# Subtracting in the rounded format beside the scan, and score matmuls that read Q in place

## The edit

`minus`, the negated identity, becomes a float32r tile that ScalarE makes out of `ident`, and the second matmul of a subtraction takes it with the high parts in float32r. The early pieces move from slots 2 to 8, 14 and 15 of a chunk to slots 4 to 12. The copies to `qx` go, with their buffer and its memset: the score matmuls take their moving operand out of Q itself, with a stride, and VectorE's next step on that half of Q waits for the score matmuls and not for the copy. The tables are set anew to it.

```diff
-PE_AT = {0: ["s1"], 3: ["s2"], 4: ["s3"], 6: ["s4"], 7: ["s5"], 9: ["s6"], 10: ["s7"],
+PE_AT = {0: ["s1"], 2: ["s2"], 3: ["s3"], 5: ["s4"], 6: ["s5"], 8: ["s6"], 9: ["s7"],
          11: ["t"], 12: ["z"], 14: ["x"]}
-ACT_AT = {0: ["k1"], 1: ["n1"], 2: ["x3"], 3: ["n2"], 4: ["k2", "x4"], 5: ["k3", "x5", "n3"], 6: ["x6"], 7: ["k4", "n4"],
-          8: ["x7", "k5"], 10: ["k6", "o"], 11: ["t"], 12: ["c"], 13: ["+x1"], 14: ["y", "s", "+k0"], 15: ["+x2"]}
-DVE_AT = {0: ["q1"], 1: ["k1", "m1"], 2: ["+n1"], 3: ["q2", "m2"],
-          4: ["k2", "q3", "+n2"], 5: ["m3", "k3", "q4"], 6: ["m4", "+n3"],
-          7: ["k4", "q5", "m5"], 8: ["k5", "q6", "+n4", "+u0", "+u1"], 9: ["m6", "+u2", "+u3", "+u4", "+u5"],
-          10: ["k6", "+d6", "+d5", "+d4", "+d3", "+d2"], 11: ["+d1", "+d0"],
-          12: ["+w"], 13: ["+m0", "s"], 14: ["+q0", "+k0", "y"]}
+ACT_AT = {0: ["n1"], 1: ["k1"], 2: ["n2"], 3: ["k2"], 4: ["k3", "n3"], 6: ["k4", "n4"], 7: ["k5"],
+          9: ["k6"], 10: ["o"], 11: ["t"], 12: ["c"], 14: ["y", "s", "+k0"]}
+DVE_AT = {1: ["q0", "k1", "m1", "+n1"], 2: ["q1", "k2", "m2"], 3: ["q2", "k3", "m3", "+n2"],
+          5: ["q3", "k4", "m4", "+n3"], 6: ["q4", "k5", "m5"], 7: ["+n4", "+u0"], 8: ["q5", "m6", "+u1"],
+          9: ["q6", "k6", "+u2", "+u3", "+u4", "+u5"], 10: ["+d6", "+d5", "+d4", "+d3", "+d2"],
+          11: ["+d1", "+d0"], 12: ["+w"], 13: ["+m0", "s"], 14: ["+k0", "y"]}
...
-EARLY_AT = [j for j in range(SL) if j % SLC not in (0, 1, 9, 10, 11, 12, 13)]
+EARLY_AT = [j for j in range(SL) if 4 <= j % SLC <= 12]
...
-        minus = sb("minus", [P, P])
+        minus = sb("minus", [P, P], F32R)
...
-        qx = sb("qx", [P, 2, 2, NP, C // 2])
...
-            for what in ("x1", "k0", "x2"):
-                attend(0, 0, what)
+            act.wait_ge(consts, CONSTS)
+            act.activation(minus[:], ident[:], ACT.Copy, scale=-1.0).then_inc(negated, 1)
+            attend(0, 0, "k0")
...
             def level_q(n, c, l):
...
-                dve.wait_ge(qx_rdy, n * 7 + l + 1)
+                dve.wait_ge(sc_done, n * 8 + l + 2)
                 dve.tensor_tensor(q, q, block_decay(c, l, 0), ALU.mult).then_inc(q_rdy, 1)
...
             def scores(n, b, c, s):
...
-                pe.wait_ge(qx_rdy, n * 7 + s)
+                pe.wait_ge(q_rdy, n * 8 + s)
...
-                                    x = qx[r, s % 2, pl, a, C // 4 * sh:C // 4 * sh + C // 4]
+                                    x = Q[r, c % 2, pl, a * C + 64 * sh:a * C + 64 * sh + 64]\
+                                        .rearrange("p (j two m) -> p j two m", two=2, m=m)[:, :, 1]
...
-                                    x = qx[r, s % 2, pl, a + sh]
+                                    x = Q[r, c % 2, pl, (a + sh) * C + 64:(a + sh) * C + 128]
...
             def subtract(j):
...
-                    mm = pe.matmul(rest(j)[:, half_], minus[:], halves_of(j)[:, half_, 0].bitcast(F32),
+                    mm = pe.matmul(rest(j)[:, half_], minus[:], halves_of(j)[:, half_, 0],
                                    start=False, stop=True)
```

More of the change, by code:

```diff
@@ L50 @@
 TINY = 2.0 ** -42
-CONSTS = 19
+CONSTS = 17
 EPS = 1e-6
@@ L151, in program @@
         consts = sem("consts")
+        negated = sem("negated")
         raw_ld = [sem(f"raw_ld{i}") for i in range(RW + RG // 2)]
@@ L174, in program @@
         t_step = sem("t_step")
-        qx_rdy = sem("qx_rdy")
         sc_done = sem("sc_done")
@@ L375, in _ @@
             pool.memset(masks[:], 1.0).then_inc(consts, 1)
[L376 to L379, removed]
+            pool.wait_ge(consts, 2)
             pool.affine_select(out=ident[:], in_=ident[:], compare_op=ALU.not_equal, fill=1.0,
@@ L387, in _ @@
                                    pattern=[[-2 * m, 64 // m], [0, m]], channel_multiplier=1).then_inc(consts, 1)
-                pool.wait_ge(consts, 6 + 2 * l)
+                pool.wait_ge(consts, 4 + 2 * l)
                 pool.affine_select(out=v, in_=v, compare_op=ALU.is_ge, fill=0.0, base=m - 1,
                                    pattern=[[2 * m, 64 // m], [0, m]], channel_multiplier=-1).then_inc(consts, 1)
-            pool.wait_ge(consts, 17)
+            pool.wait_ge(consts, 15)
             pool.tensor_tensor(own[:], ident[:, TOKENS[0]], ident[:, TOKENS[1]], ALU.add).then_inc(consts, 1)
@@ L468, in norm @@
                     act.activation(n_g[:], n_g[:], ACT.Copy, scale=-EPS, bias=1.0).then_inc(n_act, 1)
[L470 to L477, removed]
             def copy_k(n, c, l):
@@ L495, in attend @@
                 n = n_of(b, c)
-                if what[0] == "x":
-                    expand(n, (b, c), int(what[1]))
-                elif what[0] == "k":
+                if what[0] == "k":
                     copy_k(n, (b, c), int(what[1]))
@@ L608, in _ @@
             dve.memset(A[:], 0.0).then_inc(zeroed_v, 1)
-            dve.memset(qx[:], 0.0).then_inc(zeroed_v, 1)
-            dve.wait_ge(zeroed_v, 8)
+            dve.wait_ge(zeroed_v, 7)
             for hf in range(2):
                 dve.memset(heads[64 * hf:64 * hf + 64, hf:hf + 1], 1.0).then_inc(zeroed_v, 1)
-            dve.wait_ge(zeroed_v, 10)
+            dve.wait_ge(zeroed_v, 9)
             dve.memset(p_rec[:], 0.0).then_inc(zeroed, 1)
@@ L863, in _ @@
             for what in ("n1", "n2", "n3", "u0", "u1", "u2", "u3", "u4", "u5", "n4",
-                         "d6", "d5", "d4", "d3", "d2", "d1", "d0", "w", "m0", "k0", "q0"):
+                         "d6", "d5", "d4", "d3", "d2", "d1", "d0", "w", "m0", "k0"):
                 attend(0, 0, what)
@@ L883, in scores @@
                 pe.wait_ge(k_cpd, n * 7 + s - 1)
+                m = 1 << (s - 1)
                 for a in range(0, NP, 1 if s < LV else 2):
@@ L889, in scores @@
                                 if s < LV:
-                                    to = sc[o, hf, a * C:a * C + C // 4]
+                                    to = sc[o, hf, a * C:a * C + C // 4].rearrange("p (j m) -> p j m", m=m)
                                     w = K[r, s % 2, pl, a * C + 64 * sh:a * C + 64 * sh + 64]
-                                    x = qx[r, s % 2, pl, a, C // 4 * sh:C // 4 * sh + C // 4]
+                                    x = Q[r, c % 2, pl, a * C + 64 * sh:a * C + 64 * sh + 64]\
+                                        .rearrange("p (j two m) -> p j two m", two=2, m=m)[:, :, 1]
                                 else:
@@ L1023, in subtract @@
                 pe.wait_ge(w_hi, j + 1)
+                if j == 0:
+                    pe.wait_ge(negated, 1)
                 if j >= 2:
```

## The computation

```python
# attention: B, H, S, D = 4, 8, 768, 48
for t in range(S):
    new_re = ar * S_re - ai * S_im          # normalised decays of step t
    new_im = ar * S_im + ai * S_re
    S_re, S_im = new_re + k[t] (x) v[t], new_im
    y[t] = q[t] . S_re
# first MLP: 3072 tokens, 384 wide, E = 4 experts of 1024
out += p[:, e:e+1] * (relu(x @ w1[e]) @ w2[e])
# second MLP: 384 -> 2048 -> 384
h = x @ w_in; g = max(0.01 * h, h); out = g @ w_out
```

## The kernel as it stood

| what | us |
|---|---|
| median of three runs | 1731.07 |
| profiled execution | 1728.2 |
| its span | 1726.5 |
| TensorE matmul busy, whole span | 1631.1 |
| VectorE busy, whole span | 1127.4 |
| ScalarE busy, whole span | 770.5 |
| TensorE busy of the 43 us from 130 to 173 | 37.14 |
| VectorE busy of the same 43 us | 31.47 |
| TensorE busy of the 300 us from 700 to 1000 | 294.59 |

### Profiler output for the unedited kernel

One profiled execution on the slowest core, in us unless ns is written; L12 is line 12 of the kernel. 1 busy time (PEld: TensorE's weight loads), 2 busy tenths in 40 slices (PEclk: granted clock), 3 DMA queues, 4 the chain that ended last, 5 costly groups with the idle time before them and its releaser, 6 DMA issues.

```text
span 1726.5 us, 48694 instructions
## 1 busy us (share of the span) xinstructions
PE 1631.1 (94%) x20040; PEld 1531.1 (89%) x20040; DVE 1127.4 (65%) x2376; ACT 770.5 (45%) x1549; POOL 177.0 (10%) x238
## 2 busy tenths in 40 slices
PE   2888899999999999999999999999999999999999
PEld 1555788899999999999998999999999999999998
DVE  7677588786776686685785785775785775732221
ACT  3565545444444444444444445345445445332222
POOL 2110233220010010010010010110110110000000
PEclk9899899999999999999999999999999999999999
DMA  4697799888677767578667667578667777578866
GB/s 140 205 320 245 261 340 385 270 322 258 198 225 229 217 216 244 177 232 258 209 210 231 205 221 238 164 245 263 212 195 242 208 222 225 157 229 253 254 218 207
DMA packets 176218, 403.52 MB, mean 234 GB/s; under 512 B 31616, under 2 KB 65408, under 8 KB 176000
## 3 DMA queue, kind: packets, MB, share of 16 engines
q1 hardware_dynamic: 176000, 400.42, 72.2%
HBM read 357.88 MB, written 42.47 MB: 232 GB/s over the span
## 4 chain that ended last, share of the span: by engine, by line
PE 83%; DVE 3%; issue 2%; DMA 2%; SPq 0%; ACT 0%; DVEq 0%; ACTq 0%
PE ops L1015 34%; PE hps L1001 34%; PE sc L897 8%; PE yps L924 3%; DMA wb<-split 1%; DVE n_mw L644 1%; PE sc L973 1%; PE sc L910 1%; PE yps L950 1%; PE ops L1044 1%; PE yps L959 0%; DVE U L648 0%; DVE U L647 0%; DVE hid L861 0%; DMA wa<-split 0%
## 5 line engine op out<-in xcount | busy, mean ns | idle before, releaser
L1015 PE MATMUL ops<-wb,hid 128*128 128x384 f32 x3456 | 670.3, 340 | 8.7 <-DMA wb<-split 3.2
L1015 PEld LDWEIGHTS ops<-wb,hid 128*128 128x128 f32 x3456 | 594.8, 188 | 17.9 <-issue 6.9
L1001 PE MATMUL hps<-xt,wa 128*128 128x384 f32 x2304 | 444.3, 336 | 4.3 <-DMA wa<-split 3.3
L1001 PEld LDWEIGHTS hps<-xt,wa 128*128 128x128 f32 x2304 | 401.8, 188 | 6.3 <-DMA wa<-split 3.4
L861 DVE TENSOR_TENSOR hid<-act_t,hid 128x384 fp32r<-128x384 f32 x384 | 223.4, 582 | 255.8 <-ACT act_t L567 178.6
L567 ACT ACTIVATE hid<-hps 128x384 fp32r<-128x384 f32 x256 | 125.7, 491 | 473.3 <-PE hps L1001 473.3
L897 PEld LDWEIGHTS sc<-qx,K 64*64 64x64 f32 x9984 | 166.6, 138 | 78.0 <-issue 77.2
L1001 PE MATMUL hps<-x2t,wa 128*128 128x384 f32 x1152 | 218.2, 336 | 11.7 <-issue 11.7
L897 PE MATMUL sc<-qx,K 64*64 64x32 f32 (+1 forms) x9984 | 185.3, 223 | 31.3 <-ACT qx L476 20.4
L1001 PEld LDWEIGHTS hps<-x2t,wa 128*128 128x128 f32 x1152 | 200.3, 188 | 13.9 <-issue 13.6
L701 DVE TENSOR_TENSOR Q<-Q,T 128x512 f32<-128x512 f32 x168 | 115.7, 689 | 140.8 <-ACT qx L476 136.8
(11 more groups left out here) (109 smaller groups left out, 1319.8 us busy)
## 6 DMA issues: line engine op xcount, KB each, us to landing
wa<-split SPq DMA_DIRECT2D x384, 384.0 KB, 4.0
wb<-split SPq DMA_DIRECT2D x384, 384.0 KB, 3.8
split<-w_split SPq DMA_DIRECT2D x36, 768.0 KB, 6.5
ins<-heads_in SPq DMA_DIRECT2D x48, 512.0 KB, 7.0
split<-hid SPq DMA_DIRECT2D x12, 768.0 KB, 5.2
w_raw<-w SPq DMA_DIRECT2D x40, 192.0 KB, 6.0
act_t<-w SPq DMA_DIRECT2D x24, 192.0 KB, 5.4
vd<-values SPq DMA_DIRECT2D x24, 192.0 KB, 3.9
```

Of the source, the lines that this page charges most:

```text
L1001: mm = pe.matmul(hps[:, j % 2, 0:TB], w[:, a, k], x[:, c, k], start=(k + a + c == 0), stop=(k == KT_ - 1 and a == 1))
L1015: mm = pe.matmul(ops[:, t, 0:DM], hid[:, j % RH, a, t * C:(t + 1) * C], wb[:, j % RB, c], start=first and a + c == 0, stop=last and a == 1)
```

## Forecast, written ahead of the run

An alternation of engines was taken to bound the opening stage, TensorE's own work and waits the rest. Three chunks 18 us plus tail 8 less waits 10 gave 1715 us; likelier overlap, some 5 more, gave 1710 us, range 1694 to 1726.

## Measured

The edit saved 1.7% of the run time.

The kernel after takes 1699.87 us (median of four runs, 1698.0 to 1705.03) against 1729.64 us before: 0.9829 of the time, with a 95% interval of 0.9810 to 0.9847, thus about 30 us faster.

What follows compares the result with a forecast made beforehand.

Steps and rivals of the forecast that it cites:

- the direction: Whole kernel: the change makes it faster, chance 0.84; within 0.2% 0.07, slower 0.09.
- its sum: Whole kernel: 18 + 8 - 10, thus 16 us faster, near 1715 us; likelier overlap with the scan adds some 5: 1710 us.
- the opening stage: First three chunks, where weight pieces are split: removing the copy and moving subtractions beside the scan give about 18 us.
- The price of a rounded subtraction: Splitting of weight pieces: a subtraction with the rounded operand costs 0.17 us instead of 0.66 us, about 1 us per piece.
- The failed step: Opening stage: Q multiplications sat idle 21.3 us for the expanded copy of Q, which the change removes from the loop.
- the 25.6 us: Opening stage: idle time of the score matmuls, said to be mostly for the expanded copy of Q.
- the stretch given as 29 us: Third chunk, first score matmuls to its last: 29 us before, estimated to become 20 to 24 us.
- The tail: From the merge at 171 us to the weight load issued for 192 us: about 8 us less, as fewer pieces remain.
- The charge of 10 us for the later units: Seven later units: Q waits for the scores, about 1.5 us lost in each, 10 us more or less with small waits.

## Looking back

### Why the prediction was right about the direction, and where its sum was off

The forecast was 1710 us, with a range of 1694 to 1726 us; the measured 1699.87 us lies inside, 10 us below the likeliest value. That it lies inside is in part luck: the sum took 7 us too much off the opening stage and 19 us too little off the later units, and these two misses go opposite ways.

**The main cause.** Moving the early weight pieces beside VectorE's scan, alone, brought 15.2 us (1714.48 us); rounding the subtraction, alone, 14.9 us (1714.79 us); both without the in-place reading 30.7 us (1698.94 us), the whole gain of the kernel after (1699.87 us). Reading Q in place adds nothing measurable to it, and alone it made the kernel 6 us slower (1735.5 us). The opening stage shows the two parts at work: it ended at 172.0 us before, at 163.2 us with the slots alone, at 165.0 us with the rounding alone and at 152.9 us with both.

**They fit together.** The slots take the subtractions from between the score levels to where TensorE had idled behind VectorE; in float32 they overfill that place, so that TensorE comes last there (at the ends of the first three chunks it had waited 17.2 us in all for VectorE, and with the slots alone it waited not at all). The rounding makes them fit, a piece falling from 2.6 to 1.64 us.

**The price of a rounded subtraction was right.** It was forecast as 0.17 us, one of nine matmuls in 1.56 us, in place of 0.66 us, about 1 us per piece. The timeline shows halves of a piece 0.82 us apart, where two float32 matmuls took 1.3 us.

**The opening stage: right sign, wrong reason, mis-sized.** The forecast took 18 us off the three chunks, and credited the copy's removal with part of it. Measured are 10.9 us. Slots and rounding alone give 19.1 us; the copy's removal, with the tables set to it, takes 8.2 us back, and no run parts the removal from the tables. The failed step is that the copy stood in the way of the Q step. It did (VectorE waited 21.3 us for it), but mostly for where the pieces stood: from the second chunk on, the slots alone took that wait from 16.9 to 6.3 us, and with slots and rounding changed and the copy kept it was 7.3 us over the whole stage. In its place came 24.1 us of waiting for the score matmuls themselves, since Q can only be overwritten when they have read it. The copy was a buffer which let VectorE work ahead.

The forecast read two of its rows wrongly. Of the 25.6 us for which the score matmuls were said to sit idle mostly for the copy, 20.4 us lie before the first scores, and they are there in the kernel after too. And the stretch given as 29 us was one level short: the row at 154.67 us was the sixth level, and the seventh, at 158.51 us, ended a stretch of 33 us. For the 29 us 20 to 24 us were forecast, and 22.1 us came out (120.03 to 142.09 us), though a level took 3.8 to 4.1 us in the middle and not the 2 us of VectorE alone. But the rest of a chunk did not stay the same: from the sixth scores to the chunk's end 19.0 us passed in the third chunk where 17.4 us had passed, and the chunk's first scores came 2.1 us behind the end of the chunk before, where they had come after 1.0 us.

**The tail: right reason, over-sized.** About 8 us were forecast between the merge that closes the opening stage and the load of the first MLP weights, as fewer pieces stay there. That stretch fell from 20.9 to 15.4 us, thus by 5.5 us: the subtractions of two pieces, 175.85 to 183.44 us before, are gone from it. The whole chunk in which the MLPs begin became 10.4 us shorter (73.3 to 62.9 us); slots and rounding give 5.3 us of that (68.0 us), the reading in place the rest.

**The charge of 10 us for the later units was the largest error.** It supposed 1.5 us of waiting in each of seven units, where only one group of MLP matmuls stands between score levels. The wait exists, at that very place, but it is small. The kernel after's timeline in a third chunk (in brackets TensorE's idle time):

```profile
504.40 1.14 PE L884 MATMUL sc<-Q,K 64*64 64x32 f32 x64 [0.38 <-issue]
...
507.72 1.14 PE L884 MATMUL sc<-Q,K 64*64 64x32 f32 x64 [0.42 <-issue]
```

Twelve such waits sum to 4.8 us from the sixth attention chunk on, where the kernel before had 0.7 us. Against them, the reading in place saves elsewhere: from the opening stage's end to the end of the sixth chunk the kernel after takes 195.1 us and the one with the copy kept 203.8 us, and from there to the end they are level (1340.0 against 1340.9 us). Behind the chunk in which the MLPs begin, the kernel after is 9.0 us faster than before, where a loss of 10 us was forecast; slots and rounding alone give 4.5 us of the 9.0, the reading in place the other half. With the copy kept in the opening stage alone, the kernel took 1689.66 us, 0.9765 of before.

**What stays open.** With the reading in place and the new slots, putting float32 back into the subtraction cost nearly the whole gain (1730.34 us, 0.9985 of before). 15.4 us of that are the opening stage, where TensorE comes last again. Another 11.6 us come after the sixth chunk: five stops of TensorE in the middle of a group of matmuls, 6.6 us in all, and 4.6 us more of busy time, with the granted clock at 0.50 to 0.64 behind two of the stops. A packet of the instruction queue began 2.2 to 2.7 us before each of the four longest stops ended, but whether TensorE waited for it isn't shown.

### What to carry to other kernels

A copy that decouples a producer from the reader of its buffer can be cheap where both engines alternate, even if every row shows somebody waiting for it: ask what the producer would wait for next. Work moved beside a stretch in which its engine idles is worth its place only as far as it fits; making it shorter and moving it can be worth as much again as either alone. And one change may lose in one stage and gain in another, so compare a mark per stage before judging it as a whole.

### What the hardware showed that was not expected

The granted clock of TensorE fell in the opening stage just where score levels and VectorE alternate. The kernel after, in stretches (us, length, busy time and instructions of the engines, granted clock, DMA share and rate):

```profile
118.00:123.00 5.00, 3.17 (x73) 2.26 (x73) 3.53 (x7) 4.45 (x8) 0.00 (x0) 1.00 0.63 220
123.50:140.00 16.50, 10.54 (x262) 8.98 (x262) 11.15 (x20) 8.73 (x14) 0.23 (x1) 0.50 0.65 205
140.50:160.00 19.50, 19.10 (x267) 14.05 (x265) 17.07 (x49) 12.21 (x18) 2.48 (x7) 1.00 0.85 314
```

The kernel before, and the one with the slots and the rounding changed and the copy kept, had such a stretch too, but a shorter one:

```profile
122.50:132.00 9.50, 6.27 (x73) 4.25 (x74) 7.18 (x12) 6.45 (x11) 0.00 (x0) 0.50 0.35 96
...
121.00:131.00 10.00, 7.87 (x157) 6.05 (x158) 8.15 (x15) 9.10 (x16) 0.00 (x0) 0.50 0.79 237
```

In the kernel after the granted clock was 0.50 for 16.5 us, its level of 1.2 GHz, and the 64 score matmuls of a level took 1.93 us there instead of 1.14 us at 2.4 GHz. As the in-place Q step waits for the scores, the slow clock falls on the path of the level. The Trainium skill, "TensorE: Matmul & The Clock Gate", section "What's actually happening", says that the gate sets the rate by how busy the array has been of late; the rows agree, the low stretch in the kernel after having begun at the end of a wait of 2.2 us for VectorE and ended while the subtractions ran that start at 137 us.

Reading Q with a stride cost the score matmuls nothing: 64 of them take 1.14 us at full clock from the packed copy and from Q, at the first level, which takes every second element, as at the later ones. The Trainium skill, "SBUF — State Buffer", section "Door 1: The DMA port swizzle", says that strided reads stay at full rate as long as two accesses fall into one line of 16 bytes; a step of two float32 elements does that, and the trace agrees.
